# The first network's fp32 square moves from VectorE to ScalarE, and the last tile's store to SP's queue

## What was changed

ScalarE makes the ReLU, then the fp32 square into `tmp1`, then the rounding copy into `hid1`; VectorE waits for the copy and subtracts. The square waits until VectorE has read `tmp1` for the block before. The last tile is stored by SP in four transfers of 128 rows, each behind its copy out of PSUM, where GpSimd issued eight of 64 rows; GpSimd waits for the stores of the tiles before, and SP for the last.

```diff
+            for s in range(SUBS):
+                sp.wait_ge(o_dve if s % 2 else o_act, 2 * (TILES - 1) + s // 2 + 3)
+                sp.dma_start(out_tile[PAIRS - 1, 1][P * s:P * s + P], y_out[:, s, :]).then_inc(last_stored, 16)
+            sp.wait_ge(last_stored, 16 * SUBS)
...
-            store_pair(PAIRS - 1, False)
-            pool.wait_ge(out_stored, OUTS * TILES)
+            store_tile(GROUPS2(PAIRS - 1, 0), store_rows(PAIRS - 1, 0))
+            pool.wait_ge(out_stored, OUTS * (TILES - 1))
...
             def relu_square(t, f):
                 act.wait_ge(h_psum, F1 * t + f + 1)
                 act.wait_ge(h_sq, F1 * t + f + 1)
-                act.wait_ge(h_hi, F1 * t + f + 1)
                 nc.scalar.activation(tmp0[:, :], hb[f % 2][:, :], ACT.Relu).then_inc(h_relu, 1)
                 act.wait_ge(h_relu, F1 * t + f + 3)
+                act.wait_ge(h_lo, F1 * t + f + 1)
+                nc.scalar.activation(tmp1[:, :], tmp0[:, :], ACT.Square).then_inc(h_sq, 1)
+                act.wait_ge(h_sq, F1 * t + f + 2)
                 act.wait_ge(y_step, F1 * t + f + 1)
-                nc.scalar.activation(hid1[:, f % RING1, 0, :], tmp0[:, :], ACT.Square).then_inc(h_hi, 1)
+                nc.scalar.activation(hid1[:, f % RING1, 0, :], tmp1[:, :], ACT.Copy).then_inc(h_hi, 1)
...
-            def square_cut(t, f):
-                dve.wait_ge(h_relu, F1 * t + f + 3)
-                dve.wait_ge(h_lo, F1 * t + f + 1)
-                nc.vector.tensor_tensor(tmp1[:, :], tmp0[:, :], tmp0[:, :], ALU.mult).then_inc(h_sq, 1)
-                dve.wait_ge(h_sq, F1 * t + f + 2)
+            def cut_hidden(t, f):
                 dve.wait_ge(h_hi, F1 * t + f + 2)
                 nc.vector.tensor_tensor(hid1[:, f % RING1, 1, :], tmp1[:, :], f32(hid1[:, f % RING1, 0, :]),
                                         ALU.subtract).then_inc(h_lo, 1)
```

More of the change, by code:

```diff
@@ L224, in chunk_attention_two_ffn @@
         o_act, o_dve = sem("o_act"), sem("o_dve")
-        out_stored = sem("out_stored")
+        out_stored, last_stored = sem("out_stored"), sem("last_stored")
         f32 = lambda ap: ap.bitcast(F32)
@@ L720, in _ @@
             act.sem_inc(h_hi, 1)
+            act.sem_inc(h_sq, 1)
             act.sem_inc(mid_stored[0], 16)
@@ L879, in _ @@
         def _(dve):
-            dve.sem_inc(h_sq, 1)
             dve.sem_inc(h_lo, 1)
@@ L953, in tile1 @@
                     if kind == "H" and (f < F1 or more):
-                        square_cut(t, f)
+                        cut_hidden(t, f)
                     for c, part in behind(place) if more else []:
@@ L990, in _ @@
             for f in range(LAG):
-                square_cut(0, f)
+                cut_hidden(0, f)
             with dve.Fori(0, PAIRS) as j:
```

## What the kernel has to compute

```python
# attention: q, k, v are (8, 8, 576, 64); every chunk of 64 rows attends to itself
scores = scale * q_c @ k_c.T
attn = exp(scores - max(scores)); attn = attn / (sum(attn) + 1e-09)
x = (attn @ v_c)                          # (4608, 512) after a transpose

# first network, d_ff = 2048
h = np.maximum(x @ w_in, 0.0)
x = (h * h) @ w_out

# second network, d_ff = 1536
g = x @ w_gate
out = (g * (1 / (1 + exp(-g))) * (x @ w_val)) @ w_out
```

## Baseline

| what | us |
|---|---|
| time, median of 3 runs | 1725.99 (1725.73 to 1726.19) |
| time of the profiled execution | 1726.4 |
| its span | 1724.8 |
| TensorE busy (matmul) | 1688.7 |
| VectorE busy | 987.8 |
| ScalarE busy | 430.1 |
| GpSimd busy | 480.2 |

### Profiler output for the unedited kernel

One profiled execution on the slowest core, in us unless ns is written; L12 is line 12 of the kernel. 1 busy time (PEld: TensorE's weight loads), 2 busy tenths in 40 slices (PEclk: granted clock), 3 DMA queues, 4 the chain that ended last, 5 costly groups with the idle time before them and its releaser, 6 DMA issues.

```text
span 1724.8 us, 27275 instructions
## 1 busy us (share of the span) xinstructions
PE 1688.7 (98%) x9576; PEld 1381.0 (80%) x9576; DVE 987.8 (57%) x1514; ACT 430.1 (25%) x696; POOL 480.2 (28%) x718
## 2 busy tenths in 40 slices
PE   6899999999999999999999999999999999999997
PEld 5678888888888888888888888888888888888885
DVE  4874757666575657465434355565556555565551
ACT  1222222222222222222222222132113221232221
POOL 5977667677676400000400000000000000000001
PEclk8899999999999999999999999999999999999999
DMA  7534534344443412120515555526553565436521
GB/s 169 149 87 115 121 105 99 98 123 107 113 114 106 92 49 40 44 44 25 196 31 147 179 171 156 146 76 190 171 154 97 166 174 150 123 88 182 145 59 41
DMA packets 267565, 200.15 MB, mean 116 GB/s; under 512 B 202656, under 2 KB 202656, under 8 KB 265376
## 3 DMA queue, kind: packets, MB, share of 16 engines
q1 hardware_dynamic: 248672, 132.18, 30.4%
q0 software_dynamic: 17600, 57.69, 10.3%
q10 hardware_dynamic: 1152, 8.39, 1.2%
HBM read 155.19 MB, written 42.99 MB: 115 GB/s over the span
## 4 chain that ended last, share of the span: by engine, by line
PE 95%; DVE 2%; SPq 1%; DMA 1%; issue 0%; ACT 0%; POOL 0%; DVEq 0%; ACTq 0%
PE acc L483 40%; PE hb L483 37%; PE ab L483 15%; PE ab L525 1%; SPq L286 1%; PE ab L501 1%; DVE tmp L945 1%; DMA kn<-in_k 1%; DVE tmp L923 0%; DVE hid L948 0%; POOL out L451 0%; PE acc L512 0%; DVE total L919 0%; DVE pt L934 0%; DVE qt L897 0%
## 5 line engine op out<-in xcount | busy, mean ns | idle before, releaser
L483 PE MATMUL acc<-hid,w 128*128 128x512 f32 x1728 | 427.0, 396 | 1.8 <-DVE hid L948 1.8
L483 PE MATMUL hb<-x,w 128*128 128x512 f32 x1728 | 419.4, 391 | 3.7 <-DVE kt L897 2.8
L483 PEld LDWEIGHTS hb<-x,w 128*128 128x128 f32 x1728 | 324.2, 188 | 73.4 <-DVE kt L897 3.6
L483 PEld LDWEIGHTS acc<-hid,w 128*128 128x128 f32 x1728 | 321.6, 189 | 71.9 <-issue 2.2
L483 PE MATMUL acc<-w,hid 128*128 128x512 f32 x1296 | 303.6, 389 | 0.0
L483 PEld LDWEIGHTS acc<-w,hid 128*128 128x128 f32 x1296 | 243.3, 188 | 50.5
L945 DVE TENSOR_TENSOR tmp<-tmp 128x512 f32<-128x512 f32 x144 | 118.5, 823 | 286.4 <-ACT tmp L745 264.9
L483 PE MATMUL hb<-xc,w_slot 128*128 128x512 f32 x1008 | 246.2, 389 | 0.1
L483 PE MATMUL ab<-xc,w_slot 128*128 128x512 f32 x1008 | 246.0, 389 | 0.0
L483 PEld LDWEIGHTS hb<-xc,w_slot 128*128 128x128 f32 x1008 | 189.1, 188 | 39.9 <-issue 0.7
L483 PEld LDWEIGHTS ab<-xc,w_slot 128*128 128x128 f32 x1008 | 189.2, 188 | 39.2
(11 more groups left out here) (103 smaller groups left out, 1397.9 us busy)
## 6 DMA issues: line engine op xcount, KB each, us to landing
w_slot<-sums SPq DMA_DIRECT2D x384, 256.0 KB, 2.9
sums<-cut_out POOLq DMA_DIRECT2D x96, 256.0 KB, 3.0
vn<-in_v SPq DMA_DIRECT2D x144, 64.0 KB, 2.5
out<-y_out POOLq DMA_DIRECT2D x72, 128.0 KB, 2.8
qn<-in_q SPq DMA_DIRECT2D x128, 64.0 KB
kn<-in_k SPq DMA_DIRECT2D x128, 64.0 KB
mid<-y_raw ACTq DMA_DIRECT2D x8, 1024.0 KB, 4.1
b_raw<-mid POOLq DMA_DIRECT2D x4, 2048.0 KB, 8.8
```

Of the source, the lines that this page charges most:

```text
L483: mm = nc.tensor.matmul(dst, stat[a], mov[b], start=first and i == 0, stop=last and i == 2, skip_group_check=more)
```

## Forecast, written ahead of the run

TensorE was taken to bound the kernel almost everywhere once its blocks run back to back, soon after 89 us. Opening -6.5, joints +2 and end -1 sum to -5.5 us: 1720.5 us, range 1716.5 to 1724.5 us.

## On the chip

The kernel now needs 0.52% less time.

| what | us |
|---|---|
| time, median of 5 runs | 1717.12 (1716.04 to 1719.38) |
| time of the kernel before, beside it, median of 5 runs | 1726.19 (1725.73 to 1726.54) |
| ratio, with its 95% interval | 0.9948 (0.9936 to 0.9960) |
| time of the profiled execution | 1717.12 |
| its span | 1715.5 |

The kernel became 9.1 us faster, 0.5%. The page of the kernel after has these totals: span, then busy time, share of the span and instructions of each engine.

The account below looks back on a forecast made before the run.

Parts of the forecast that it names:

- the opening: Chain of 24 to 125 us: VectorE squares (12.0 us) become 6.3 us on ScalarE; saves 5.7, with shorter idle gaps 6.5 us.
- the joints: End of each of 8 tiles: 0.6 us longer chain spends 0.5 us slack, about 0.2 us lost each, 2 us in all.
- the term of the end: Last copy out of PSUM (1713.38 us) to GpSimd's last issue (1715.75 us): SP's four issues save 1 us of 2.4 us.
- The strongest way to the other side: Softmax late while GpSimd cuts weights: 20 attention units of five tiles lose 0.5 us each, 10 us, giving 1730.5 us.

## Review

### Why the direction was right and two of the three terms were wrong

The forecast was 1720.5 us, 5.5 us faster, from three terms: 6.5 us won in the opening, 2 us lost at the joints between tiles, 1 us won at the end. Measured were 1717.12 us, 9.1 us faster than the kernel before beside it. The direction held and the range (1716.5 to 1724.5 us) contains the time, but that is luck: the gain lies almost wholly in the term that was given 1 us, and the opening, which was to carry it, won 2.0 to 3.4 us instead of 6.5 and gave them back.

**The main cause: GpSimd's drain left the end of the execution.** In all six kernels traced, GpSimd's last wait is followed by a drain of about 6 us on that engine (an instruction that only orders others, which the profile's views leave out), and the execution isn't over before it ends. Before, GpSimd waited for the last tile's store, so the drain (6.44 us, from 1718.14 us) stood behind everything. With SP issuing that store and waiting for it, GpSimd's last wait is over at 1685 us, and its drain (5.78 us) lies beside TensorE's work. Putting only the store on SP took 1717.04 us, the whole gain. Letting GpSimd wait for SP's store as well, one wait and nothing else, took 1723.09 us, so 6.05 us of the 8.8 us hang on that wait, and the drain behind it took 5.78 us. The remaining 2.75 us are about 0.65 us of shorter drain (6.44 to 5.78 us, GpSimd issuing eight transfers less) and, by what is left, 2.1 us of faster store. Most of that is fewer issues queueing up behind the last copy: with four transfers instead of eight from GpSimd itself the kernel took 1723.94 us, 1.9 us less than before, 0.33 us of it a shorter drain, and its last issue ended 0.83 us behind the last copy instead of 2.37.

**The step that failed: the term of the end.** The prediction took the end to be the distance from the last copy (1713.38 us) to GpSimd's last issue (1715.75 us), 2.4 us, and allowed 1 us of it because the same megabyte had to be moved. But the span ended at 1724.8 us, 9.05 us behind that last issue, while the transfers were over by about 1717.5 us. That gap stood in the profile before the change: the last row of the timeline against the span. The sum has no term for it and doesn't ask what filled it; GpSimd's drain in the instruction records did, and the change moved the wait that it follows. The other half of the term, that the megabyte still had to be moved and so left 1 us, was too small: the store became about 2.1 us faster. From its first packet to its last the megabyte took 4.92 us in eight transfers from GpSimd, 3.21 us in four from GpSimd and 2.90 us in four from SP, so the number of transfers did most of that and the queue little.

The Trainium skill, "DMA: Bandwidth & Descriptors", section "Specifications", gives a first byte after about 1 us on GpSimd's path and about 0.6 us on SP's. The traces agree in direction: the median from issue to landing of the same 256 KB transfer was 2.5 us from GpSimd and 2.0 us from SP.

**The opening: right mechanism, oversized.** It was forecast that five slow squares on VectorE (12.0 us of the chain) would become ScalarE work of 6.3 us, 5.7 us saved and 6.5 with shorter idle gaps. The squares did leave the chain, and ScalarE's pieces came to 6.5 us. But TensorE's dense stretch began only 2.0 us earlier. The squares stood beside GpSimd's cuts of the weights; GpSimd went on cutting, and VectorE's remaining pieces took about 2.9 us more of the chain: the subtraction 6.3 us instead of 5.6, the softmax's scaling 7.5 instead of 6.1 (one piece 2.73 us instead of 1.25) and its addition 3.6 instead of 2.8. The term took the slow work out and left the rest of VectorE's work beside GpSimd as it was. The 2.0 us also hold scatter from ahead of the squares. Counted from the first hidden block, the same step came 34.2 us later in the kernel after and with the square moved alone, and 36.2 to 37.6 us later in the four kernels with the square on VectorE: 2.0 to 3.4 us won, against the 6.5 forecast. The 0.8 us counted for shorter stretches at half clock can't be told from scatter: from 50 to 70 us the mean granted clock was 0.91 before and 0.99 after, but also 0.99 with the store moved alone and the squares where they were.

The Trainium skill, "SBUF — State Buffer", section "SBUF: two separate sides", says that VectorE with two operands in SBUF and a GpSimd operation that reads SBUF exclude each other for the whole instruction. The trace of the kernel after agrees: the subtraction that started 0.08 us behind a cut of 2.40 us took 2.87 us and ended 0.55 us behind the cut, where it takes 0.69 us at its shortest.

**The joints: right mechanism, a little smaller.** The longer chain for one hidden block (ReLU, square, copy, subtraction) was forecast to use up a slack of 0.5 us at the end of each of 8 tiles and lose 0.2 us there, 1.6 us by that product and 2 us in the sum. In the kernel after, the first hidden block behind the last attention cut waits in all eight, its weight load by 0.26 us or more. The loads run ahead of the matmuls, so TensorE loses less: the lead over the kernel before drops by about 0.15 us at four such joints (0.21 to 0.05 us between 706 and 734 us), by 0.67 us where two waits meet (1.24 to 0.57 us between 424 and 453 us), and hardly at two where the kernel before waits as well, a step later; that is 1.3 us over the seven joints up to 800 us. Waits for the softmax take most of the other 0.9 us of the lead. So no worth of the square's move can be told: alone it took 1725.19 us against 1725.84, ratio 0.9996 (0.9986 to 1.0006).

**The strongest way to the other side** was that the longer chain would make the softmax late too, and 20 attention units would lose 0.5 us each to that. Six blocks that a softmax holds up did wait, by 0.17 to 0.40 us at their weight load, and the total given back up to 800 us was about 2 us, not 12.

What stays open: the traces show that the drain exists, how long it is and that its length goes here with the number of transfers GpSimd issued, not what GpSimd does in it.

### What to carry to other kernels

Compare the end of the last listed row with the end of the span; if several empty microseconds lie between, look in the instruction records for the engine whose last wait ended last, and let an engine with a cheap ending take the last store and its wait (here SP: 0.4 us from store seen to span's end, GpSimd: 6.8). Taking a slow operation off an engine that collides with another need not save its whole duration, since what is left on that engine can inherit the collision (here 12.0 us of squares left the chain and 2.0 to 3.4 us were won). A lead won at the start of a kernel counts only if every later hand-over has the slack for the longer chain that bought it.

### What the runs showed of the hardware that was not expected

GpSimd's drain at the end took 6.44 us with 284 transfers issued by GpSimd in the execution, 6.11 us with 280 and 5.78 us with 276, the same to 0.01 us wherever two kernels have the same number: 0.08 us for each transfer between these counts. It took as long at 1685 us, beside TensorE's work, as at 1716 us with nothing else running. The length isn't in proportion to the number: 276 times 0.08 us would be 22 us. All stores that GpSimd had issued were waited for before it began. A drain of GpSimd at the start of each execution, ahead of its first transfer, took 0.18 us. SP's drain at the end, by the same records, took 0.007 us, although SP had issued 858 transfers in the kernel after.
